# Three raw buffers and another order of loads, roundings and stores for the block sums of the second layer's weights

### What is the reference?

```python
attn_out = _attn_ref(q, k, v)                  # local window plus pooled attention, 4 x 8 x 576 x 64
x = attn_out.transpose(0, 2, 1, 3).reshape(2304, 512)
h = np.maximum(x @ w_in1, 0.0)                 # 512 -> 2048
x = h * h @ w_out1                             # 2048 -> 512
h = x @ w_in2
g = np.maximum(h, 0.0) + np.log1p(np.exp(-np.abs(h)))
return g @ w_out2
```

### What was edited?

The raw weights get three buffers (`RAW`) where they had two, and `s_part` starts 1024 elements later. Three units are loaded before the last tile and a fourth behind `load_xp`. The first two roundings come at steps 12 and 15 of tile 6 (before: the first at step 15, the second at step 1 of tile 7), the other six at steps 1, 3, 6, 8, 10, 12 of tile 7 (before: 3, 5, ..., 13). GpSimd makes the remainder of unit 0 before `x_split_lo` of tile 7, and from then on the sums of a unit stand one unit ahead of the remainders. SyncE issues the store of unit 0 at step 0 and that of unit `f // 2 + 1` at each even step, ahead of `store_wo`, with the load of the fourth unit after it behind. Apart from that, two of the seven roundings of `x2` (`B22`, `T4`) move behind the next unit's `seed`, for the second and later groups of tokens. In `s_sums`, whose lines are cut, the index of `st` becomes `u % RAW` where it was `u % 2`, and so does that of its semaphore.

```diff
--- before.py
+++ after.py
@@ -150,8 +150,9 @@
         y2 = sb("y2", [P, 2, DM])
         p5 = sb("p5", [P, HF])
 
-        st = at("st", staging, [P, 2, 2 * DM])
-        s_part = at("s_part", staging + 4 * DM, [P, 2, 2, 2 * DM], F32R)
+        RAW = 3
+        st = at("st", staging, [P, RAW, 2 * DM])
+        s_part = at("s_part", staging + RAW * 2 * DM, [P, 2, 2, 2 * DM], F32R)
 
         used[0] = 2 * FC * 2 * DM
         x2_raw = sb("x2_raw", [P, KC, HS])
@@ -244,7 +245,7 @@
         wo_stored = [sem(f"wo_stored{f}") for f in range(FC)]
         wo_loaded = [sem(f"wo_loaded{i}") for i in range(2)]
 
-        st_loaded = [sem(f"st_loaded{i}") for i in range(2)]
+        st_loaded = [sem(f"st_loaded{i}") for i in range(RAW)]
         st_summed = sem("st_summed")
         sh_ready = sem("sh_ready")
         sl_ready = sem("sl_ready")
@@ -550,9 +551,9 @@
                 nc.scalar.activation(x_hi[:, T % 2, kc], xs[:, T % 2, kc], ACT.Copy).then_inc(xh_ready, 1)
 
...
+        S_AT = (1, 3, 6, 8, 10, 12)
+
         def s_hi(a, u):
             a.wait_ge(st_summed, 4 * u + 4)
             if u >= 2:
                 a.wait_ge(s_stored[u % 2], 16 * (u // 2))
-            nc.scalar.activation(s_part[:, u % 2, 0], st[:, u % 2], ACT.Copy).then_inc(sh_ready, 1)
+            nc.scalar.activation(s_part[:, u % 2, 0], st[:, u % RAW], ACT.Copy).then_inc(sh_ready, 1)
 
         def s_lo(pool, u):
             pool.wait_ge(sh_ready, u + 1)
-            nc.gpsimd.tensor_tensor(s_part[:, u % 2, 1], st[:, u % 2], s_part[:, u % 2, 0].bitcast(F32),
+            nc.gpsimd.tensor_tensor(s_part[:, u % 2, 1], st[:, u % RAW], s_part[:, u % 2, 0].bitcast(F32),
                                     ALU.subtract).then_inc(sl_ready, 1)
 
         def x2_sum_of(pool, i, t):
@@ -918,10 +921,10 @@
                 sp.dma_start(wo_ring[:, k % 2].bitcast(F32), wo_dram[k % FH]).then_inc(wo_loaded[k % 2], 16)
 
             def load_st(u):
-                if u >= 2:
-                    sp.wait_ge(sl_ready, u - 1)
-                sp.dma_start(st[:, u % 2, 0:DM], w2[u, :, 0:DM]).then_inc(st_loaded[u % 2], 16)
-                sp.dma_start(st[:, u % 2, DM:2 * DM], w2[FH + u, :, 0:DM]).then_inc(st_loaded[u % 2], 16)
+                if u >= RAW:
+                    sp.wait_ge(sl_ready, u - RAW + 1)
+                sp.dma_start(st[:, u % RAW, 0:DM], w2[u, :, 0:DM]).then_inc(st_loaded[u % RAW], 16)
+                sp.dma_start(st[:, u % RAW, DM:2 * DM], w2[FH + u, :, 0:DM]).then_inc(st_loaded[u % RAW], 16)
 
             def store_s(u):
                 sp.wait_ge(sl_ready, u + 1)
@@ -1000,11 +1003,12 @@
 
                     sp.wait_ge(prod_used, 2 * NPROD * (TILES - 1))
                     sp.wait_ge(up_spread, TILES - 1)
-                    load_st(0)
-                    load_st(1)
+                    for u in range(RAW):
+                        load_st(u)
                     sp.wait_ge(x_ready, KC * (TILES - 1))
                     sp.wait_ge(ys_stored, 16 * KC * (TILES - 2))
                     load_xp()
+                    load_st(RAW)
                 output_store(T - 1)
                 if T == 2:
                     local_load_qk(4)
@@ -1024,12 +1028,14 @@
             for f in range(FC):
                 sp.wait_ge(g_free, FC * (TILES - 1) + f + 1)
                 weight_load(sp, f, w2)
+                if f == 0:
+                    store_s(0)
+                if f % 2 == 0 and f // 2 + 1 < FH:
+                    store_s(f // 2 + 1)
+                    if f // 2 + RAW + 1 < FH:
+                        load_st(f // 2 + RAW + 1)
                 if f >= 7:
                     store_wo(f - 7)
-                if f % 2 == 0:
-                    store_s(f // 2)
-                    if f // 2 + 2 < FH:
-                        load_st(f // 2 + 2)
             sp.wait_ge(h_ready, FC * TILES)
             load_x2(1)
             output_store(TILES - 1)
@@ -1155,17 +1161,17 @@
                 if T == TILES - 2:
                     s_sums(pool, 0)
                     s_sums(pool, 1)
+                    s_lo(pool, 0)
                 if x_at == NPROD:
                     x_split_lo(pool, T + 1)
                 if T + 2 < TILES:
                     for i in range(NPROD):
                         value_mult(pool, T + 2, i)
 
-            for u in range(2, FH):
-                s_lo(pool, u - 2)
-                s_sums(pool, u)
-            s_lo(pool, FH - 2)
-            s_lo(pool, FH - 1)
+            for u in range(1, FH):
+                if u + 1 < FH:
+                    s_sums(pool, u + 1)
+                s_lo(pool, u)
             for t in range(4):
                 x2_sum_of(pool, 1, t)
             for b in range(7):
@@ -1236,10 +1242,10 @@
                         x_split_hi(a, T + 1)
                     if T and A_next < KC * B and f == 15:
                         pair_exp(a, A_next)
-                    if T == TILES - 2 and f == 15:
-                        s_hi(a, 0)
-                    if T == TILES - 1 and f % 2 == 1 and f // 2 + 1 < FH:
-                        s_hi(a, f // 2 + 1)
+                    if T == TILES - 2 and f in (12, 15):
+                        s_hi(a, (f - 12) // 3)
+                    if T == TILES - 1 and f in S_AT:
+                        s_hi(a, 2 + S_AT.index(f))
 
             first_masks(a)
             first_exp(a, 0)
@@ -1399,6 +1405,9 @@
                 seed(k)
                 if k == 0:
                     x2_split_hi(1, T4)
+                elif u == 0:
+                    x2_split_hi(i, B22)
+                    x2_split_hi(i, T4)
                 if u == 1 and i > 1:
                     output_copy2(i - 1, 2)
                     output_copy2(i - 1, 3)
@@ -1411,10 +1420,7 @@
                 softplus_parts(FH + 2 * k)
                 if split:
                     x2_split_hi(i + 1, T3)
-                    x2_split_hi(i + 1, B22)
                 softplus_parts(FH + 2 * k + 1)
-                if split:
-                    x2_split_hi(i + 1, T4)
             for m in range(SUB2):
                 output_copy2(TILES2, m)
 
```

More of the change, by code:

```diff
@@ L552, in s_sums @@
         def s_sums(pool, u):
-            pool.wait_ge(st_loaded[u % 2], 32 * (u // 2 + 1))
-            a11, a12 = st[:, u % 2, 0:HF], st[:, u % 2, HF:DM]
-            a21, a22 = st[:, u % 2, DM:DM + HF], st[:, u % 2, DM + HF:2 * DM]
+            pool.wait_ge(st_loaded[u % RAW], 32 * (u // RAW + 1))
+            a11, a12 = st[:, u % RAW, 0:HF], st[:, u % RAW, HF:DM]
+            a21, a22 = st[:, u % RAW, DM:DM + HF], st[:, u % RAW, DM + HF:2 * DM]
             nc.gpsimd.tensor_tensor(a22, a21, a22, ALU.add).then_inc(st_summed, 1)
```

### Where does the old version spend its time?

How to read it: one execution, slowest core, us unless ns; L and a number is a source line. 1 busy time by engine, 2 the same in 40 slices (tenths; PEclk the granted TensorE clock), 3 DMA queues, 4 the chain that set the end, 5 groups by cost and what they waited for, 6 DMA issues and landing times.

```text
span 936.8 us, 16054 instructions
## 1 busy us (share of the span) xinstructions
PE 888.5 (95%) x6259; PEld 826.3 (88%) x6259; DVE 618.4 (66%) x958; ACT 455.2 (49%) x1081; POOL 440.5 (47%) x244
## 2 busy tenths in 40 slices
PE   9999999999999999999876779999999999999997
PEld 7788999999999999999876768888899889988886
DVE  4687776776676656552222288777877787787675
ACT  6565545635455455544544263444543554354442
POOL 8779978686976858584244333110411221040000
PEclk9999999999999999999877979999999999999999
DMA  9752151323212131002568968822443252234222
GB/s 306 248 191 99 57 157 69 133 82 133 83 68 80 68 108 43 20 8 68 204 226 295 325 235 279 305 90 91 154 134 118 91 180 91 93 119 144 96 90 90
DMA packets 40843, 128.14 MB, mean 137 GB/s; under 512 B 4176, under 2 KB 12880, under 8 KB 35648
## 3 DMA queue, kind: packets, MB, share of 16 engines
q1 hardware_dynamic: 40768, 127.12, 39.2%
HBM read 100.89 MB, written 26.21 MB: 136 GB/s over the span
## 4 chain that ended last, share of the span: by engine, by line
PE 73%; DVE 10%; POOL 6%; DMA 5%; issue 3%; ACT 2%; SPq 1%; ACTq 0%; POOLq 0%; DVEq 0%
PE bank L743 18%; PE bank L792 18%; PE bank L1811 15%; PE bank L1764 14%; DMA st<-in_w 4%; PE bank L329 2%; POOL prod L505 2%; DVE g_lo L1665 2%; DVE sp_err L1649 2%; POOL s_part L572 1%; DVE sp_err L1653 1%; DVE sp_err L1647 1%; DVE sp_exp L1658 1%; PE bank L638 1%; DVE w_lo L821 1%
## 5 line engine op out<-in xcount | busy, mean ns | idle before, releaser
L743 PE MATMUL bank<-x_hi,w_hi 128*128 128x288 f32 x508 | 158.7, 312 | 22.8 <-DVE g_lo L781 22.8
L781 DVE TENSOR_TENSOR g_lo<-bank,g_hi 128x288 fp32r<-128x288 f32 x128 | 58.2, 456 | 173.8 <-ACT g_hi L776 173.6
L505 POOL TENSOR_TENSOR prod<-sc,vt 128x1344 f32<-128x1344 f32 x42 | 134.8, 3227 | 58.7 <-DVE sc L493 50.1
L1811 PE MATMUL bank<-wo_ring,g_hi 128*128 128x512 f32 x512 | 160.5, 395 | 1.5 <-DVE g_lo L1665 1.5
L792 PE MATMUL bank<-g_hi,w_hi 128*128 128x288 f32 x512 | 152.9, 299 | 1.2 <-DVE g_lo L781 1.2
L743 PE MATMUL bank<-x_lo,w_hi 128*128 128x288 f32 x508 | 153.6, 302 | 0.0
L743 PE MATMUL bank<-x_hi,w_lo 128*128 128x288 f32 x508 | 153.6, 302 | 0.0
L792 PE MATMUL bank<-g_lo,w_hi 128*128 128x288 f32 x512 | 152.1, 297 | 0.0
L792 PE MATMUL bank<-g_hi,w_lo 128*128 128x288 f32 x512 | 152.0, 297 | 0.0
L459 POOL TENSOR_TENSOR prod<-qt,kt 128x1344 f32<-128x1344 f32 x42 | 130.6, 3117 | 21.4 <-DVE sc L466 17.9
L1341 ACT ACTIVATE sp_abs<-bank 128x512 f32<-128x512 f32 x72 | 42.5, 591 | 183.3 <-DVE bank L1675 156.0
(11 more groups left out here) (145 smaller groups left out, 1968.2 us busy)
## 6 DMA issues: line engine op xcount, KB each, us to landing
wo_ring<-wo_scratch SPq DMA_DIRECT2D x32, 1024.0 KB, 4.8
w_raw<-in_w SPq DMA_DIRECT2D x32, 512.0 KB, 6.0
s_scratch<-s_part SPq DMA_DIRECT2D x8, 1024.0 KB, 4.9
qk<-in_qk_grp SPq DMA_DIRECT2D x12, 576.0 KB, 4.7
kt<-in_k_loc SPq DMA_DIRECT2D x7, 960.0 KB, 5.1
vt<-in_v_loc SPq DMA_DIRECT2D x7, 960.0 KB, 4.7
vg<-in_v_grp SPq DMA_DIRECT2D x16, 320.0 KB, 3.5
x_scratch<-ys SPq DMA_DIRECT2D x32, 144.0 KB, 2.9
```

Of the source, the lines that this page charges most:

```text
L505: nc.gpsimd.tensor_tensor(dst, pb, win, ALU.mult).then_inc(prod_ready[m % 2], 1)
L743: last = nc.tensor.matmul(h_ps[f % 2][:, 0:NT], w[:, f, wc], x[:, T % 2, kc], start=(kc == 0 and i == 0), stop=(kc == KC - 1 and i == 2))
L781: nc.vector.tensor_tensor(g_lo[:, f % 2], h_ps[f % 2][:, 0:NT], g_hi[:, f % 2].bitcast(F32), ALU.subtract).then_inc(g_ready, 1)
L1811: last = nc.tensor.matmul(y_ps[m][:], g[:, n % 4, gc], wo_ring[:, k % 2, int(second), lo], start=(u == 0 and c < 2 and j == 0), stop=(u == ...
```

### How long did it take before?

| | before |
|---|---|
| time, median of 3 (lowest to highest) | 941.11 us (939.86 to 944.89) |
| time of the profiled execution | 938.85 us |
| its span | 936.8 us |
| TensorE matmul busy | 888.5 us (95%) |
| VectorE busy | 618.4 us (66%) |
| ScalarE busy | 455.2 us (49%) |
| GpSimd busy | 440.5 us (47%) |
| DMA | 128.14 MB, mean 137 GB/s |
| chain that ended last | TensorE 73%, VectorE 10%, GpSimd 6%, DMA 5% |

### Did it help?

Run time went down by 2.9%.

The changed kernel takes 914.71 us (median of 4, 909.83 to 916.77) against 940.52 us (median of 4): ratio 0.9708, 95% interval 0.9655 to 0.9762, or about 26 us less. Its profiled execution took 912.71 us with a span of 910.6 us. TensorE is busy for 880.4 us (97%), ScalarE for 456.3 us, GpSimd for 443.6 us; the DMA moves the same 128.14 MB. Where the time went is read from four marks on ScalarE: the activation (`g_hi`) of step 5 of the last tile, that of step 15, which is the last of the first layer, the first softplus of the second layer and the first `seed`.

What follows compares the result with a forecast made beforehand. It took the serial refill of two raw buffers, not TensorE, to bound the last tile. 15 us from six rounds plus about 9 at the last store, less some 4 for a new wait, made about 20: 921 us, range 909 to 932.

Steps and rivals of the forecast that it cites:

- the place: The change acts in the last tile of the first layer and the short stage behind it, where TensorE is not the limit.
- the main mechanism: Last tile: refilling two raw buffers ends last, 11.6 us from load to load; a third takes the load's latency off the loop.
- the pace of the steps: Last tile of the first layer: two steps take about 9 us, set by the DMA; six rounds give 2.5 us each, 15 us.
- the turn to the second layer: Behind the last step ScalarE waits 11.1 us for the last store of sums; issued two steps earlier, about 9 go.
- The new wait: The third rounding, now at step 1, needs the first store, issued only behind step 0; costs some 4 us.
- The moved roundings of `x2`: The roundings of x2 moved by the change were put at nothing.
- The strongest way to the other side: Bunched stores at step 0 and loads crowd the DMA; roundings wait for stores, weights come late; near 946 us, slower 0.05.

### Why was the prediction right, and which of its terms were off?

The forecast was 921 us (909 to 932), and 914.71 us came out. The direction, the place and the main mechanism held. The sizes of two terms did not, and they erred to opposite sides: the pace of the steps gave about 11 us more than forecast, the turn to the second layer about 5 us less. That the time lies so near the forecast owes something to this.

**The main cause is the third raw buffer.** Put into the old kernel alone, with its loads one unit ahead and every rounding and store where it was, it gave 916.58 us against 939.93 us: 23.4 of the 25.2 us that the whole change gives against the same 939.93 us. Taken out of the changed kernel again, with all else of the change kept, the time rose to 931.52 us, and the serial loop came back: load 5.5 us, four sums, remainder 2.3 us, next load, 11.9 us for a unit that has two hidden steps, 6.4 us of matmuls together, to hide in. The shares, 23.4 us alone and 16.8 us on top of the rest, differ because the rest (earlier roundings and stores) gives 8.4 us without the buffer and no measurable time with it.

**Why two buffers were not enough.** Two buffers should let a load run beside sums. They did not, since GpSimd's queue made the remainder of unit `u - 1`, which frees its buffer, only behind the sums of unit `u`, which wait for a load. With the remainders moved ahead of the next sums and still two buffers, the kernel took 928.38 us, 11.6 us less than before, and the refills came two to a turn of 20 us. So the count of buffers and the order of the queue that frees them act together. The prediction had the loop a little wrong here: it counted the rounding in it, and said that ScalarE stands in it. The chain before goes from the last sum of a unit straight to a remainder on the same engine (start us, us, what):

```profile
473.18 0.73 POOL st L562
473.91 2.31 POOL s_part L572
```

It is the remainder of the unit before, whose rounding was done 10 us earlier. ScalarE waited for the loop but was no part of it.

**The step that was mis-sized: the pace of the loop.** The prediction gave each of six rounds of two steps 2.5 us: 11.6 us before, less about 9 us after, because two steps ask for 2.5 to 3 MB and the DMA had moved 284 GB/s at a share of 0.85. It took that rate as near the ceiling. Between the activations of steps 5 and 15 the kernel before took 60.8 us (466.11 to 526.93), 12.2 us for two steps, and the changed one 34.6 us (469.83 to 504.46), 6.9 us for two. So five rounds gave 5.2 us each, 26.2 us in all, where 15 us were forecast. From 470 to 500 us the DMA moved 386 GB/s; at this rate 2.5 to 3 MB take 6.5 to 7.8 us, by an estimate from that row. So the DMA may still set the pace, as the prediction had it, only at a higher rate; the matmuls of two steps take 6.4 us, and no run tells the two limits apart. The low rate before was what the serial loop asked for: with the third buffer alone the DMA moved 383 GB/s from 470 to 500 us where it had moved 247. The trace before already hinted at it: cut into 40 slices of 2.6 us, the stretch from 440 to 545 us has slices with 404 and 412 GB/s and others with none. The Trainium skill, in "DMA: Bandwidth & Descriptors", section Specifications, gives about 358 GB/s of HBM for a core and a fabric ceiling of 435 GB/s; the 386 and 401 GB/s here lie above the first and below the second.

**The new wait cost about what was forecast.** The third rounding, moved to step 1, was to wait some 4 us for the first store. ScalarE stands there for 8.55 us, twice as long, but the kernel before also waits, 6.4 us for sums at step 3, and by the activation of step 5 the changed kernel is 3.7 us behind (469.83 against 466.11). With the 26.2 us won from there on, this makes the 22.5 us at the last activation of the first layer.

**The wait at the turn to the second layer gave less.** Of the 11.1 us before the first softplus about 9 us were to go. The wait fell to 4.0 us, but the marks show only 4.2 us won between the last activation and the first softplus (22.5 to 26.7 us). The wait itself lost 7.1 us, but a wait of 2.8 us for a weight load now stands ahead of it (the rounding of weights at 507.69 us). The prediction's reading of the old wait, the last store queued behind other work, was right: before, the last remainder began at 525.4 us and takes 2.35 us, but its store was issued at 532.17 us, 7.3 us ahead of the softplus. With the third buffer alone, the last store still two steps later than in the changed kernel, the wait was 10.6 us.

**The moved roundings of `x2`** were put at nothing, and from the first seed to the end the two kernels differ by 0.4 us (356.1 and 355.7 us). No run has this part alone.

**The strongest way to the other side** was that roundings wait for stores instead of sums and the time ends near 946 us. ScalarE does wait for stores instead of sums now, but for 11.3 us in all, and it did not come to that. It is how the change fails if only half of it is made: with the roundings at their new steps and the stores back at their old ones, behind the raw load of the step, the kernel took 942.77 us, and ScalarE waited 42.1 us for stores.

### What carries over to other kernels?

When loads, compute and stores around a small ring of buffers run one after another, look first at which queue frees a buffer and what stands ahead of that instruction: an in-order queue can turn two buffers into one, and either another order or one more buffer opens the loop. A DMA rate that was measured while the DMA waited for others is no ceiling; size the gain by the engine that will limit next as well. Where a step is moved earlier, move the transfers that free its output with it.

### What did the runs show of the hardware that was not expected?

Over 30 us of mixed loads and stores in transfers of 0.14 to 1 MB a single core moved 401 GB/s. The share reported for that stretch is 1.04, which is above all there is, so a share near 1 is a rough figure.

Transfers took longer to land. The median of the 512 KB weight loads rose from 6.0 to 7.8 us, that of the 1024 KB stores from 4.9 to 7.7 us. For the stores the higher rate is not the whole reason: with the stores put back at their old steps, each right behind a raw load, they took 7.4 us, though the DMA moved 157, 216 and 297 GB/s in the three stretches from 440 to 530 us, much as before the change (193, 247 and 284 GB/s).

Where TensorE stood idle, the granted clock was lower too. In both stretches from 470 to 530 us before it was 0.83 of full on the mean, so between the two levels of 1.2 and 2.4 GHz, with TensorE busy for 20.7 and 23.4 of 30 us; after, it was full in both, with TensorE busy for 28.8 and 27.0 us. TensorE's busy time for the same 6259 matmuls fell from 888.5 to 880.4 us.
